# Moving the first unit's output stores and one pair's transpositions a few granules later

### What is the reference?

```python
def _attn_ref(q, k, v) -> np.ndarray:
    B, H, S, D = q.shape            # 8, 8, 576, 64
    pool = 8
    Sp = S // pool
    scale = 1.0 / np.sqrt(D)
    k_p = k.reshape(B, H, Sp, pool, D).mean(axis=3)
    v_p = v.reshape(B, H, Sp, pool, D).mean(axis=3)
    scores = scale * np.matmul(q, k_p.transpose(0, 1, 3, 2))
    scores = scores - np.max(scores, axis=-1, keepdims=True)
    attn = np.exp(scores)
    attn = attn / (np.sum(attn, axis=-1, keepdims=True) + 1e-09)
    return np.matmul(attn, v_p).astype(np.float32)

def _moe_ref(x, w_in, w_out, s, b) -> np.ndarray:
    h = x @ w_in
    r = np.maximum(h, 0.0)
    g = s * (r * r) + b
    return (g @ w_out).astype(np.float32)

def _moe2_ref(x, w_in, w_out) -> np.ndarray:
    h = x @ w_in
    g = h * (1.0 / (1.0 + np.exp(-h)))
    return (g @ w_out).astype(np.float32)

def reference(**kwargs):
    ...
    x = np.ascontiguousarray(attn_out.transpose(0, 2, 1, 3)).reshape(B * S, H * D)
    x = _moe_ref(x=x, **moe_kwargs)
    return _moe2_ref(x=x, **moe2_kwargs)
```

### What was edited?

The four stores are no longer issued ahead of the second unit, but one each in its slots 11, 13, 15 and 17, behind the attention steps of the slot and ahead of its other work. In the table of the second unit, the first pair's steps from the first transposition on are moved: the transpositions from slots 2 and 4 to 4 and 6, the low part of the second from 5 to 6, the first product with the values from 6 to 8, the second from 8 to 9, and the last addition from 8 to 9.

```diff
+
+FIRST_STORES = (11, 13, 15, 17)
...
 SEVEN = (
-    (0, 0, 0, 0, 1, 2, 2, 4, 5, 6, 8, 8, 8),
+    (0, 0, 0, 0, 1, 4, 4, 6, 6, 8, 8, 9, 9),
     (13, 14, 14, 14, 15, 18, 19, 20, 21, 22, 22, 24, 24),
...
             act.wait_ge(f_yact, 2)
             act.wait_ge(f_ydve, 2)
-            for n in range(4):
-                store_y(-1, n)
             for ph in range(PHASES):
                 for slot in range(SLOTS):
                     for turn in turns_at(ph // 2, ph % 2 * SLOTS + slot):
                         attention(*turn)
+                    if ph == 0 and slot in FIRST_STORES:
+                        store_y(-1, FIRST_STORES.index(slot))
                     if slot < SLOTS_UP:
                         up_slot(ph, slot)
```

### Where does the old version spend its time?

How to read it: one execution, slowest core, us unless ns; L and a number is a source line. 1 busy time by engine, 2 the same in 40 slices (tenths; PEclk the granted TensorE clock), 3 DMA queues, 4 the chain that set the end, 5 groups by cost and what they waited for, 6 DMA issues and landing times.

```text
span 1609.4 us, 23158 instructions
## 1 busy us (share of the span) xinstructions
PE 1573.0 (98%) x9234; PEld 1515.2 (94%) x9234; DVE 1039.4 (65%) x1088; ACT 877.8 (55%) x1024; POOL 242.9 (15%) x281
## 2 busy tenths in 40 slices
PE   8999998998999999999999999999999999999999
PEld 7999988998899999999999999999999999999998
DVE  6797787677655578477557846754674774466264
ACT  5775654754645754654565455447545545753442
POOL 5130230222220122122012211301210000000000
PEclk9999999999999999999999999999999999999999
DMA  6999998998898767777777677787677678666665
GB/s 204 342 360 360 341 347 337 338 313 287 303 337 289 236 225 242 234 235 275 267 227 235 227 239 235 262 275 237 234 223 237 207 274 270 224 226 223 223 223 188
DMA packets 124074, 424.89 MB, mean 264 GB/s; under 512 B 13120, under 2 KB 19264, under 8 KB 121920
## 3 DMA queue, kind: packets, MB, share of 16 engines
q1 hardware_dynamic: 117424, 413.98, 75.0%
q10 hardware_dynamic: 6544, 9.44, 1.6%
HBM read 346.95 MB, written 76.41 MB: 263 GB/s over the span
## 4 chain that ended last, share of the span: by engine, by line
PE 86%; DVE 6%; DMA 4%; ACT 2%; issue 1%; ACTq 0%; SPq 0%; POOL 0%; DVEq 0%; POOLq 0%
PE a_ps L915 20%; PE a_ps L892 20%; PE b_ps L892 15%; PE b_ps L915 15%; PE a_ps L818 3%; DMA xa_dram<-probs 3%; PE a_ps L842 2%; PE t_ps L772 2%; PE t_ps L785 2%; PE t_ps L753 2%; PE b_ps L818 1%; DMA ring<-w_dram 1%; PE t_ps L842 1%; PE b_ps L842 1%; DMA w_dram<-w_stage 1%
## 5 line engine op out<-in xcount | busy, mean ns | idle before, releaser
L892 PE MATMUL a_ps<-xc_hi,ring 128*128 128x432 f32 (+1 forms) x1280 | 360.6, 348 | 2.3 <-ACT gq L1123 1.6
L915 PE MATMUL a_ps<-sp_hi,ring 128*128 128x432 f32 (+1 forms) x1280 | 348.4, 347 | 4.1 <-DMA ring<-w_dram 4.1
L892 PE MATMUL b_ps<-xc_hi,ring 128*128 128x432 f32 (+1 forms) x960 | 274.3, 349 | 1.6 <-DVE gq L1374 1.6
L1413 DVE TENSOR_TENSOR sp_lo<-gq,sp_hi 128x1728 fp32r<-128x1728 f32 (+3 forms) x130 | 193.1, 1504 | 115.0 <-ACT sp_hi L1097 114.5
L915 PE MATMUL b_ps<-sp_hi,ring 128*128 128x432 f32 (+1 forms) x960 | 261.0, 346 | 0.0
L915 PEld LDWEIGHTS a_ps<-sp_hi,ring 128*128 128x128 f32 x1280 | 235.5, 189 | 12.6 <-issue 3.9
L892 PEld LDWEIGHTS a_ps<-xc_hi,ring 128*128 128x128 f32 x1280 | 235.6, 189 | 11.3 <-ACT gq L1123 2.1
L892 PE MATMUL a_ps<-xc_lo,ring 128*128 128x432 f32 (+1 forms) x640 | 222.1, 347 | 0.0
L915 PE MATMUL a_ps<-sp_lo,ring 128*128 128x432 f32 (+1 forms) x640 | 221.6, 346 | 0.0
L892 PEld LDWEIGHTS b_ps<-xc_hi,ring 128*128 128x128 f32 x960 | 177.1, 189 | 8.2 <-DVE gq L1374 2.4
L915 PEld LDWEIGHTS b_ps<-sp_hi,ring 128*128 128x128 f32 x960 | 175.9, 188 | 5.9
(11 more groups left out here) (178 smaller groups left out, 2451.1 us busy)
## 6 DMA issues: line engine op xcount, KB each, us to landing
ring<-w_dram SPq DMA_DIRECT2D x560, 512.0 KB, 4.3
w_dram<-w_stage SPq DMA_DIRECT2D x32, 1024.0 KB, 6.0
w_dram<-ring SPq DMA_DIRECT2D x48, 512.0 KB, 5.2
w_raw<-weights SPq DMA_DIRECT2D x16, 1024.0 KB, 6.9
v_stage<-vP SPq DMA_DIRECT2D x30, 288.0 KB
k_stage<-kT SPq DMA_DIRECT2D x29, 288.0 KB, 4.1
q_sb<-qT SPq DMA_DIRECT2D x29, 288.0 KB, 4.7
xa_dram<-probs SPq DMA_DIRECT2D x28, 288.0 KB, 5.3
```

Source lines behind the costliest of these rows:

```text
L892: last = nc.tensor.matmul(bank[:, half, 0:th], w, xc_of(x, th)[:, j, k, :], start=(first and k == 0 and i == 0), stop=(k == 1 and i == 2), ...
L915: last = nc.tensor.matmul(bank[:, m, 0:th], w, split_of(g, th, turn, 2 * c + half), start=(first and half == 0 and i == 0), stop=(end and ...
L1413: nc.vector.tensor_tensor(dst, src, hi, ALU.subtract).then_inc(dlo_ready, 1)
```

### How fast was the old version?

| | |
|---|---|
| median of 3 (lowest to highest) | 1613.31 us (1612.57 to 1615.85) |
| profiled execution, its span | 1611.19 us, 1609.4 us |
| PE busy in the span | 1573.0 us (98%) |
| DVE, ACT busy | 1039.4 us (65%), 877.8 us (55%) |
| out<-yb stores of 288 KB | x8, median 8.9 us from issue to landing |
| 269 to 276 us | PE 3.90, ACT 3.17 of 7 us; PEclk 1.00, DMA 1.04, 412 GB/s |
| 276 to 283 us | PE 6.62, ACT 1.64; PEclk 0.76, DMA 1.04, 410 GB/s |
| 283 to 290 us | PE 7.00, ACT 6.54; PEclk 1.00, DMA 1.02, 397 GB/s |
| 290 to 297 us | PE 7.00, ACT 4.34; PEclk 1.00, DMA 1.00, 309 GB/s |
| 297 to 304 us | PE 7.00, ACT 5.53; PEclk 1.00, DMA 0.95, 345 GB/s |
| ACT around 408 us (chain) | Silu at 399.06; subtraction from 407.12 for 0.98; exponential at 408.13 |

### What was predicted before the run?

TensorE, busy in 98% of the span, bounds the kernel. Stall 3.1 us plus low clock 1.05 and about 0.2 make 4.3; less 0.8 given back, 3.5: 1613.3 - 3.5 = 1609.8 us, range 1607.9 to 1612.6.

### What happened to the run time?

New time over old: 0.9982, so close to no change.

The changed kernel took 1610.17 us (median of 20, 1604.23 to 1613.07) where the kernel before took 1612.63 us (median of 20, 1610.17 to 1615.85). The ratio is 0.9982, with a 95% interval of 0.9974 to 0.9989: about 0.18% or 2.9 us faster, 2.5 us by the medians. The profiled execution took 1609.53 us, its span is 1607.7 us; PE is busy 1573.7 us of it.

The account below looks back on a forecast made before the run.

Parts of the forecast that it names:

- the other class: The forecast's outcome of a time within 0.2% of the kernel before, given a chance of 0.40.
- The stall: TensorE's wait before the first transposition, second unit's start: 3.5 us would shrink to 0.4, a gain of 3.1 us.
- The table load can run before the subtraction is done, as it seems to do at 408 us: On ScalarE, second unit's start: with the stores gone, the exponential starts near 271.8, 1.4 us earlier.
- the 0.4 us of the forecast: Wait still left at the third granule, which needs the first's copy: 273.25 against the second granule's end near 272.9.
- The low clock: Slow granules behind TensorE's stall, 1.05 us on one and about 0.2 us on the next, would go with the stall.
- Given back: Stores competing with ring loads, four issues on busy ScalarE and the first pair's later x store cost 0.8 us.
- The first pair's x store: It comes a granule later, near the second pair's subtraction; part of the 0.8 us given back.
- The change takes the stores out of this chain.: ScalarE's four stores, 3.65 us from 268.20, preceded table load and exponential; moving them lets the exponential start 1.4 us earlier.
- The way to the other side: Issues holding ScalarE 4 x 1.3 = 5.2 us plus 1 us ring waits outweigh 4.3: 1615.2 us; slower by over 0.2%, 0.06.

### Why was the prediction right, and which terms were not?

The prediction was 1609.8 us for 1610.17 us, and a gain of 3.5 us for 2.5 to 2.9 us measured. The time came out closer than the gain by luck: the forecast started from 1613.31 us, the median of three, and over twenty executions the kernel before took 1612.63. The prediction had the main cause right: TensorE stood 3.48 us at the start of the second unit for the first pair's transposition, its clock then ran low, and moving the steps two granules on takes that away. After the change the wait is 1.62 us in another place and the clock stays at 1.00; in the stretch from the unit's first matmul to the second pair's scores the kernel is 2.6 us faster (28.4 to 25.8 us), and behind it the next twelve slots take 22.8 us in both kernels. The chances leaned to a gain over 0.2% (0.54); the measured 0.18% is just inside the other class, and its interval reaches over the bound.

Term by term:

- **The stall, forecast 3.1 us, measured 1.9 us (3.48 to 1.62).** This is the mis-sized term. The step was "The table load can run before the subtraction is done, as it seems to do at 408 us". It did not: in the changed kernel the load of 1.28 us starts at 274.48, when the subtraction has just ended, so the exponential starts 1.40 us after it (1.44 before), and the copy that the third granule needs is late by the same amount. That this load waits and the one at 408 us does not, because here y's waits and the subtraction's meet at one exponential, is read from the records and not shown by a run. With a one-column exponential put ahead of the waits, the load ran at 266.76 and the wait fell from 1.62 to 0.35 us, next to the 0.4 us of the forecast.
- **The low clock, forecast 1.25 us, measured about 1.5 us.** What the other two terms leave of the stretch's 2.65 us is 1.46 us (2.65 = 1.86 + 1.46 - 0.67). With twelve filler matmuls in the old stall the clock stayed at 1.00, and the two granules behind it took 1.5 us less. The forecast was short by a misreading of its own rows: it put about 0.2 us on the second granule behind the stall, which took 2.07 us where a later one took 1.60. With that 0.47 us, the rows gave 1.5 us. The Trainium skill (TensorE: Matmul & The Clock Gate, "What's actually happening") has the clock at 1.2 GHz after idling and at 2.4 GHz when busy; these two waits agree: the mean granted clock is 0.76, part of the window at the lower level, behind the 3.48 us wait, and 1.00, all of it at the upper level, behind the 1.62 us one. Not every long wait does: one of 3.3 us at 388 us in the kernel before is followed by 1.00.
- **Given back, forecast 0.8 us, measured 0.67 us, but not where it was put.** The stores in slots 11 to 17 cost nothing that shows: the twelve slots from slot 13 on took 22.82 us with them and 22.81 us before, and 22.80 us with each store issued twice, with no wait of TensorE from slot 11 to 24. The first pair's x store cost nothing there either; one granule later still, it held the second pair's subtraction for 2.36 us. What costs 0.67 us is the changed table itself: the second product with the values follows one granule behind the first, and copy and addition between them do not fit. With the second product two granules behind the first the wait was gone, in three kernels.
- **"The change takes the stores out of this chain."** They were hardly in it. Moved alone they brought 0.3 us (28.1 us), since the table load stood behind the subtraction with or without them. The steps alone brought 1.6 us, and both 2.6 us: once the stall is gone, the stores in front cost 1.0 us. They cost 0.53 us in ScalarE's late start and about 0.8 us in a late ring load, and 0.43 us of that comes back at the second product. With the first granule's copy also put ahead of the exponential they cost 2.3 us.
- **The way to the other side**, issues of 1.3 us each on ScalarE, did not come: in their new place the four issues took 0.38 to 0.43 us, against 0.43, 0.87, 0.98 and 1.29 us at the front, where they followed each other directly.

So the stall brought 1.2 us less than forecast, the low clock 0.2 us more, and 0.1 us less was given back, which is the 0.9 us between the 3.5 us of the forecast and the 2.6 us of the stretch. The whole time is no finer a check: single executions of the changed kernel lie 9 us apart.

### What carries over to other kernels?

Work that stands in a wait is free only as long as the wait is; when the wait is shortened, price it again. The stores ahead of the unit cost 0.3 us in the old stall, 1.0 us with the transpositions moved, and 2.3 us with the first granule's copy ahead of the exponential as well. When an engine in program order does both a long chain's step and a short copy that the bottleneck needs soon, put the copy first: here that (the exponential one slot on) was worth another 1.3 us in the stretch, and its kernel had the lowest ratio, 0.9964 of the one before. Look for a table load that starts only when the data is ready. Here a one-column exponential ahead of the waits took it out of the chain and 1.2 us off the stretch.

### What did the runs show of the hardware that was not expected?

- **Low clocks after waits come irregularly, and go with the scatter.** After its first 20 us TensorE stood for more than 3.1 us nineteen times in the fourteen profiles; a low clock came with or just behind sixteen of these waits, and with none of the other three. It also followed some waits of 2.1 us (at 214 us in the second profile of the changed kernel) and not others. In the kernel with the steps alone moved, a wait of 3.4 us at about 387 us is followed by a clock of 0.72 over 383 to 395 us; in the kernel before, with a wait of 3.3 us in the same place, the clock is 1.00:

```profile
383.00:395.00 12.00, 8.58 (x46) 8.04 (x45) 7.23 (x13) 6.99 (x10) 0.00 (x0) 0.72 0.56 201
```

```profile
383.00:395.00 12.00, 7.46 (x55) 6.78 (x54) 8.52 (x14) 7.38 (x11) 0.00 (x0) 1.00 0.69 247
```

  In the kernel with the early table load, one execution had a mean clock of 0.999 and a span of 1602.5 us, another 0.994 and 1609.4 us. In each of the thirteen sets of executions of changed kernels the longer ones tend to have the lower clock (correlation -0.44 to -0.93).
- **A table load does not always wait for what its activation waits for.** Both orders occur in the changed kernel. At 274 us the load starts right behind the wait, and at 406 us it is done 0.58 us before the wait's end:

```profile
406.19 1.28 ACT L974 ACT_TABLE_LOAD   x1
408.05 0.80 ACT L974 ACTIVATE probs<-probs 128x720 f32<-128x720 f32 x1 [0.58 <-DVE probs L1279]
```

- **Issuing a store is dearer in a row.** Four of them took 3.65, 4.13, 4.29 and 4.61 us in four kernels with the stores in front, and 0.38 to 0.43 us each when two slots apart. There, a second store right behind the first took 0.56 to 0.77 us.
